# Recurrent attention and two feed-forward layers on one core: feed-forward in parts of 256 tokens, begun after two blocks of attention

## The edit

The feed-forward goes in 24 parts of 256 tokens (12 for each layer). A step is now two slices of the hidden columns for 256 tokens, so it has 18 matmuls up and 18 down of the same shape as before. Two blocks of attention come before the first step, the second of them in the banks of acc; ScalarE copies their first state. The other 22 are spread over layer 1, with the attention's matmuls of a step in front of its up products. A weight piece holds 256 hidden columns, six raw buffers take the place of three, and the low parts of w_in are mostly made by VectorE, those of w_out by GpSimd. All pieces of layer 1 are split in the first part (eight steps) and the slots just ahead of it. The gate writes its maximum back to hid (PSUM) in place of an SBUF tile, and up waits for the gate's end. The sums use half of acc's three banks and are copied out by one instruction at each part's end; x2 and the output have two buffers. GpSimd makes g_lo through all of layer 1. The last part is copied by ScalarE and VectorE and stored in three pieces.

The core of the diff, mostly the new lines:

```diff
-PIECES = 8
-FP = NF // PIECES
-PW = KD * FP * P
-RAWS = 3
+PARTS = BLOCKS // 2
+PT = 2 * P
+STEPS = NF // 2
+LAYER = PARTS * STEPS
+PW = KD * 2 * P
+RAWS = 6
 LAG = 2
 GB = 4
-AHEAD = 6
-HALVES = (slice(0, TOK // 2), slice(TOK // 2, TOK))
+WI, WO = 0, 1
+ORDER = [(WI, 0), (WI, 1), (WI, 2), (WO, 0), (WI, 3), (WO, 1), (WI, 4), (WO, 2),
+         (WI, 5), (WO, 3), (WI, 6), (WO, 4), (WI, 7), (WO, 5), (WO, 6), (WO, 7)]
+PIECES = len(ORDER)
...
-        x_hi = sb("x_hi", [P, 2, KD, TOK], F32R)
-        x_lo = sb("x_lo", [P, 2, KD, TOK], F32R)
+        x_hi = sb("x_hi", [P, 2, KD, PT], F32R)
+        x_lo = sb("x_lo", [P, 2, KD, PT], F32R)
         act_v = sb("act_v", [P, 2, TOK])
-        act_t = sb("act_t", [P, TOK])
         g_f = sb("g_f", [P, 2, TOK])
         g_hi = sb("g_hi", [P, GB, TOK], F32R)
         g_lo = sb("g_lo", [P, GB, TOK], F32R)
-        o_sb = sb("o_sb", [P, KD, TOK])
-        x2_in = qk_in[:, 0:KD * TOK].rearrange("p (k t) -> p k t", k=KD)
+        o_sb = sb("o_sb", [P, 2, KD, PT])
+        x2_in = qk_in[:, :].rearrange("p (r c) -> p r c", r=2)[:, :, 0:KD * PT]
...
+        def bank(n, j):
+            return acc[:, j, :] if n == 1 else att[:, j, :]
+
+        def before(n):
+            return n - 1 if n > 2 else 0
+
...
+        def by_pool(m):
+            return ORDER[m % PIECES][0] == WO or m < 2
+
+        def lo_count(m):
+            return sum(1 for i in range(m + 1) if by_pool(i) == by_pool(m))
...
+            u = PARTS - 1
+            sp.wait_ge(act_copied, 1)
+            sp.dma_start(out[u][:, 0:PT], o_sb[:, u % 2, 0, :]).then_inc(out_stored[u % 2], 16)
+            sp.wait_ge(dve_copied, 1)
+            sp.dma_start(out[u][:, PT:2 * PT], o_sb[:, u % 2, 1, :]).then_inc(out_stored[u % 2], 16)
+            sp.wait_ge(act_copied, 2)
+            sp.dma_start(out[u][:, 2 * PT:3 * PT], o_sb[:, u % 2, 2, :]).then_inc(out_stored[u % 2], 16)
...
+            gain_step(1)
+            split_lo(piece(0, WI, 0))
+            split_lo(piece(0, WI, 1))
+            gain_step(2)
+            for G in range(LAYER):
+                n = G // 4 + 2
+                if n + 1 < BLOCKS:
+                    if G % 4 == 1 and n + 1 >= B:
+                        decay_step(n + 1)
+                    if G % 4 == 2:
+                        gain_step(n + 1)
+                if G < STEPS:
+                    split_lo(piece(0, WO, G))
+                if G >= LAYER - STEPS + 3:
+                    split_lo(piece(1, WO, G - LAYER + STEPS - 3))
+                lo_step(G)
+            for j in range(STEPS - 3, STEPS):
+                split_lo(piece(1, WO, j))
...
+            def first_state_step(n):
+                act.wait_ge(kv_done, n + 1)
+                new = state[:, n]
+                kv = bank(n, 2)[:, 0:PAIRS * HEADW].rearrange("d (g e) -> d g e", g=PAIRS)
+                nc.scalar.activation(new[0:HALF, :, 0:32], kv[0:HALF, :, 0:32], ACT.Copy).then_inc(state_added, 1)
+                nc.scalar.activation(new[HALF:P, :, 32:64], kv[HALF:P, :, 0:32], ACT.Copy).then_inc(state_added, 1)
+                nc.scalar.activation(new[:, :, 64:96], kv[:, :, 32:64], ACT.Copy).then_inc(state_added, 1)
 
...
+            def out_step(part):
+                act.wait_ge(down_done, STEPS * (part + 1))
+                if 2 <= part < PARTS + 2:
+                    act.wait_ge(x2_stored[part % 2], 16 * (part // 2))
+                elif part >= PARTS + 2:
+                    act.wait_ge(out_stored[part % 2], 16 * ((part - PARTS) // 2))
+                nc.scalar.activation(o_sb[:, part % 2, :, :], acc[:, :, 0:PT],
+                                     ACT.Copy).then_inc(out_copied, 1)
...
+            split_hi(act, 0)
+            k_step(1)
+            split_hi(act, 1)
+            first_state_step(0)
+            x_step(0)
+            first_state_step(1)
+            x_step(1)
+            split_hi(act, 2)
+
+            for G in range(2 * LAYER):
+                part, j = divmod(G, STEPS)
+                n = G // 4 + 2
+                if G:
+                    hi_step(G - 1)
+                if G % 4 == 3 and n < BLOCKS:
+                    x_step(n)
+                if j == 2 and part:
+                    out_step(part - 1)
+                v_step(G)
+                if G % 4 == 0 and n < LAST:
+                    k_step(n)
+                if G < 6:
+                    split_hi(act, 3 + 2 * G)
+                    split_hi(act, 4 + 2 * G)
+                if G == 6:
+                    split_hi(act, PIECES - 1)
+                if 0 <= G - (LAYER - STEPS + 3) < STEPS:
+                    split_hi(act, piece(1, WO, G - (LAYER - STEPS + 3)))
+                if 0 <= G - (LAYER - STEPS) < STEPS:
+                    split_hi(act, piece(1, WI, G - (LAYER - STEPS)))
+                if j == 3 and PARTS <= part + 1 < 2 * PARTS:
+                    x2_step(part + 1)
+            hi_step(2 * LAYER - 1)
+            last = (2 * PARTS - 1) % 2
+            act.wait_ge(out_stored[last], 16 * (PARTS // 2 - 1))
+            act.wait_ge(last_down, 1)
+            nc.scalar.activation(o_sb[:, last, 0, :], acc[:, 0, 0:PT],
+                                 ACT.Copy).then_inc(act_copied, 1)
+            act.wait_ge(last_down, 3)
+            nc.scalar.activation(o_sb[:, last, 2, :], acc[:, 2, 0:PT], ACT.Copy).then_inc(act_copied, 1)
 
...
+            def gate_step(G):
+                dve.wait_ge(v_ready, G + 1)
+                nc.vector.tensor_tensor(hid[:, G % 2, :], hid[:, G % 2, :], act_v[:, G % 2, :],
+                                        ALU.max).then_inc(t_ready, 1)
+                dve.wait_ge(t_ready, G + 1)
+                if G >= 2:
+                    dve.wait_ge(g_lo_ready, G - 1)
+                nc.vector.scalar_tensor_tensor(g_f[:, G % 2, :], act_v[:, G % 2, :], 1.0, hid[:, G % 2, :],
+                                               ALU.min, ALU.mult).then_inc(g_ready, 1)
...
             scan_h(0)
             scan_g(0)
             kh_step(0)
+            scan_h(1)
+            scan_g(1)
+            kh_step(1)
             dve.wait_ge(pool_consts, 5)
-            for n in range(B):
-                scan_h(n + 1)
-                mask_step(n)
-                scan_g(n + 1)
-                kh_step(n + 1)
-                add_step(n)
-                x_step(n)
-
-            for T in range(TILES - 1):
-                for s in range(NF):
-                    gate_step(T, s)
-                    n = B * (T + 1) + s // 4
-                    if s % 4 == 0 and n + 1 < BLOCKS:
+            mask_step(0)
+            mask_step(1)
...
+            for G in range(LAYER):
+                n = G // 4 + 2
+                if G % 4 == 0:
+                    gate_step(G)
+                    if n + 1 < BLOCKS:
                         scan_h(n + 1)
-                    if s % 4 == 1:
-                        if n + 1 < BLOCKS:
-                            scan_g(n + 1)
+                if G % 4 == 1:
+                    if n < BLOCKS:
                         mask_step(n)
-                    if s % 4 == 2:
-                        if n + 1 < BLOCKS:
-                            kh_step(n + 1)
-                        if n < LAST:
-                            add_step(n)
-                    if s % 4 == 3:
+                    gate_step(G)
+                    if n + 1 < BLOCKS:
+                        scan_g(n + 1)
+                if G % 4 == 2:
+                    if n < LAST:
+                        add_step(n)
+                    gate_step(G)
+                    if n + 1 < BLOCKS:
+                        kh_step(n + 1)
+                if G % 4 == 3:
+                    if n < BLOCKS:
                         x_step(n)
-            dve.wait_ge(g_lo_ready, (TILES - 1) * NF)
-            for s in range(NF):
-                gate_step(TILES - 1, s)
-                if s:
-                    lo_step(TILES - 1, s - 1)
-                if s == 6:
-                    x2_step(TILES)
-            lo_step(TILES - 1, NF - 1)
-            for T in range(TILES, 2 * TILES):
-                for s in range(NF):
-                    leaky_step(T, s)
-                    if s:
-                        lo_step(T, s - 1)
-                    if s == 6 and T < 2 * TILES - 1:
-                        x2_step(T + 1)
-                lo_step(T, NF - 1)
+                    gate_step(G)
+                if G < 6:
+                    split_lo(piece(0, WI, G + 2))
+                if G > LAYER - STEPS:
+                    split_lo(piece(1, WI, G - 1 - (LAYER - STEPS)))
+                if G == LAYER - STEPS + 3:
+                    x2_step(PARTS)
+            split_lo(piece(1, WI, STEPS - 1))
+            dve.wait_ge(g_lo_ready, LAYER)
+            for G in range(LAYER, 2 * LAYER):
...
+            def up(G):
+                part, j = divmod(G, STEPS)
+                if G >= 2:
+                    pe.wait_ge(g_ready, G - 1)
+                if part in (0, PARTS):
```

(191 more changed lines are left out.)

301 lines of the change are left out of this document (104 added, 197 removed).

## The program it belongs to

```python
for t in range(S):
    state = alpha[:, :, t, :, None] * state + np.einsum('bhd,bhe->bhde', k[:, :, t], v[:, :, t])
    y[:, :, t] = np.einsum('bhd,bhde->bhe', q[:, :, t], state)
x = y.transpose(0, 2, 1, 3).reshape(B * S, H * D)

h = x @ w_in                       # layer 1, 384 -> 2048
g = np.where(h >= 1, h, np.where(h <= -1, 0.0, (h + 1) ** 2 / 4))
x2 = g @ w_out                     # 2048 -> 384

h = x2 @ w_in2                     # layer 2
g = np.maximum(0.01 * h, h)
out = g @ w_out2
```

## Where the time went without the edit

| | before |
|---|---|
| median of 3 runs | 935.36 us (934.25 to 937.79) |
| the profiled execution: time, span | 934.75 us, 932.7 us |
| TensorE busy | 900.8 us (97%), 8784 matmuls |
| VectorE, ScalarE, GpSimd busy | 532.5, 299.8, 233.0 us |
| waits of TensorE's acc products for VectorE's g_lo, whole run | 5.9 us in 7 waits, 5.1 of it between 470 and 530 us |
| first 50 us, mean of one: scan_h, its reciprocal, scan_g, k by h | 1.345, 0.181, 1.879, 0.973 us |
| first 50 us, mean of one: q gain (GpSimd), mask (two a block), x_hi, x_lo | 1.544, 0.686, 0.491, 0.548 us |
| first 50 us: VectorE's wait for the first gates (alpha) | 4.0 us |
| first 50 us: 80 score matmuls of five blocks | 9.5 us |
| g_lo on VectorE, mean over the run (112 of them) | 0.849 us |
| gate's last product (128x512, both operands in SBUF), mean over the run | 1.369 us |
| weight split, 128x768: ScalarE's high, GpSimd's low part | 0.836, 2.009 us |

### Its profile

How to read it: one execution, slowest core, us unless ns; L and a number is a source line. 1 busy time by engine, 2 the same in 40 slices (tenths; PEclk the granted TensorE clock), 3 DMA queues, 4 the chain that set the end, 5 groups by cost and what they waited for, 6 DMA issues and landing times.

```text
span 932.7 us, 20476 instructions
## 1 busy us (share of the span) xinstructions
PE 900.8 (97%) x8784; PEld 875.6 (94%) x8784; DVE 532.5 (57%) x650; ACT 299.8 (32%) x515; POOL 233.0 (25%) x165
## 2 busy tenths in 40 slices
PE   4699999999999999999999899999999999999997
PEld 3599999999999999999999899999999999999997
DVE  7697968776786888587578543333333333332322
ACT  2343233223323222322344342332332332332322
POOL 4587633333343433333233210000000000000000
PEclk8799999999999999999999999999999999999999
DMA  6633211311211121210123200100200100100000
GB/s 227 197 125 109 97 47 47 106 55 47 81 57 47 47 81 47 80 69 1 69 69 121 100 2 2 68 1 1 68 2 1 69 1 1 70 1 1 35 1 35
DMA packets 21113, 53.27 MB, mean 57 GB/s; under 512 B 2336, under 2 KB 2336, under 8 KB 21024
## 3 DMA queue, kind: packets, MB, share of 16 engines
q1 hardware_dynamic: 21024, 51.98, 17.1%
HBM read 42.53 MB, written 9.44 MB: 56 GB/s over the span
## 4 chain that ended last, share of the span: by engine, by line
PE 93%; DVE 3%; issue 1%; ACT 0%; ACTq 0%; DVEq 0%
PE acc L552 44%; PE hid L536 41%; PE att L598 4%; PE att L575 3%; DVE g_lo L464 1%; PE att L585 1%; PE att L563 1%; DVE qk_in L401 0%; DVE x_lo L438 0%; DVE act_t L446 0%; DVE g_t L395 0%; ACT o_sb L339 0%; DVE score L409 0%; ACT act_v L300 0%; DVE state L424 0%
## 5 line engine op out<-in xcount | busy, mean ns | idle before, releaser
L552 PE MATMUL acc<-g_hi,wo_hi 128*128 128x256 f32 x1152 | 234.2, 285 | 5.9 <-DVE g_lo L464 5.9
L536 PE MATMUL hid<-x_hi,wi_hi 128*128 128x256 f32 x1152 | 226.1, 278 | 3.6 <-DVE x_lo L430 3.6
L552 PE MATMUL acc<-g_lo,wo_hi 128*128 128x256 f32 x1152 | 225.6, 277 | 0.0
L536 PE MATMUL hid<-x_hi,wi_lo 128*128 128x256 f32 x1152 | 225.3, 277 | 0.0
L552 PE MATMUL acc<-g_hi,wo_lo 128*128 128x256 f32 x1152 | 225.2, 277 | 0.0
L536 PE MATMUL hid<-x_lo,wi_hi 128*128 128x256 f32 x1152 | 225.0, 277 | 0.0
L457 DVE TENSOR_TENSOR g_f<-hid,act_v 128x512 f32<-128x512 f32 x96 | 66.4, 692 | 263.1 <-ACT act_v L303 263.1
L552 PEld LDWEIGHTS acc<-g_hi,wo_hi 128*128 128x128 f32 x1152 | 174.0, 189 | 16.0 <-DVE g_lo L464 8.8
L536 PEld LDWEIGHTS hid<-x_hi,wi_hi 128*128 128x128 f32 x1152 | 174.1, 188 | 4.5 <-issue 3.8
L552 PEld LDWEIGHTS acc<-g_hi,wo_lo 128*128 128x128 f32 x1152 | 174.5, 189 | 0.0
L552 PEld LDWEIGHTS acc<-g_lo,wo_hi 128*128 128x128 f32 x1152 | 174.4, 188 | 0.0
(11 more groups left out here) (45 smaller groups left out, 514.9 us busy)
## 6 DMA issues: line engine op xcount, KB each, us to landing
raw<-w_dram SPq DMA_DIRECT2D x32, 384.0 KB, 3.2
a_in<-alpha_dram SPq DMA_DIRECT2D x24, 258.5 KB, 3.8
qk_in<-k_dram SPq DMA_DIRECT2D x24, 256.0 KB, 2.8
qk_in<-q_dram SPq DMA_DIRECT2D x24, 256.0 KB, 2.7
v_in<-v_dram SPq DMA_DIRECT2D x24, 256.0 KB, 3.3
x_scratch<-o_sb SPq DMA_DIRECT2D x6, 768.0 KB, 4.8
qk_in<-x_scratch SPq DMA_DIRECT2D x6, 768.0 KB, 5.5
out_dram<-o_sb SPq DMA_DIRECT2D x6, 768.0 KB, 4.0
```

The source lines that it names most:

```text
L536: last = nc.tensor.matmul(hid[:, s % 2, part], wt[:, f, s * P:(s + 1) * P], x[:, T % 2, f, part], start=(f == 0 and n == 0 and part is HAL ...
L552: last = nc.tensor.matmul(acc[:, o, part], wt[:, s, o * P:(o + 1) * P], g[:, s % GB, part], start=(s == 0 and n == 0 and part is HALVES[0] ...
```

## On the chip

The kernel now needs 3.0% less time.

The changed kernel takes 907.43 us (median of 4 runs, 905.95 to 908.5) against 935.18 us of the kernel before (4 runs): ratio 0.9698, interval 0.9674 to 0.9722. The profiled execution has a span of 906.7 us against 932.7, so 26.0 us are to be explained.

What follows compares the result with a forecast made beforehand. The prediction took TensorE to bound the kernel once the feed-forward runs. Its terms were 935.4 - 8.5 (front) + 4 (splits) - 3 (middle) - 2 (end) + 1 (borders of parts) = 926.9, stated as 926 us, range 917 to 935.

Steps and rivals of the forecast that it cites:

- only idle time can be won: Whole kernel: TensorE bounds it and count and shape of its products stay, so the change can win only idle time.
- Border of the layers: Between 470 and 530 us: 5.1 of TensorE's 5.9 us of waits for VectorE's g_lo; 3 left, a gain of 3.
- Borders of parts: At 23 borders of parts: single-buffered sums with a copy cost 1 us.
- Front: Start of the kernel: first up product at 23.5 us in place of 40.96, 17.5 us earlier; net gain 8.5.
- a slow first stretch: First stretch of products after the front: slow, costing 0.5 us more.
- The two blocks that moved behind the start: Two attention blocks moved behind the first up product: they cost TensorE 4.2 us each.
- Squeezed splits in the first part: First layer's splits in some eight steps: VectorE some 6 us a step against TensorE's 5.3; six steps, 4 us lost.
- The relief from the gate through PSUM: First part: the gate's last product now reads PSUM, which may shorten the 4 us loss; 926 in place of 926.9.
- End: After the last product, 5.3 us before the end: copies on two engines and three smaller stores save 2 us.
- The forecast's way to the other side: VectorE and GpSimd block each other over 14 steps, 23 borders wait: 21 and 9 us lost, near 949; slower 0.07.

## Afterwards

### Why the prediction was wrong

It was right in the direction and too small in size: 926 us with 917 to 935 was forecast, and 907.4 came. Its terms, one by one.

**The main cause of the gain is what happens at borders**, 13.2 of the 26.0 us by which the profiled execution got shorter: 9.8 at the border of the two layers and 3.4 at the tile borders inside layer 2. The forecast had 3 won at the one and 1 lost at the other, 2 in sum. That is the step that failed, 11.2 of the 17.5 us that its sum was short. Behind it stands the premise that only idle time can be won because count and shape of the products stay. At the borders the same matmuls also ran slower, by restarts, by a lower clock and by a slower pace, which no idle time shows.

- *Border of the layers, 3 us forecast, 9.8 found.* The forecast took the 5.9 us of TensorE's waits for VectorE's g_lo as all that this place costs, and kept half of it. The changed kernel has no wait there at all. And the waits were not all: from start to start of the matmuls the seven took 7.1 us, the restart behind each 0.11 more (0.8 in all). Behind the longest, in which TensorE stood for 2.4 us, the granted clock was 0.57 from 526 to 530 us, at the lower of its two levels for most of it, which cost 1.6; the tile border there cost 0.2. With g_lo of this tile moved to GpSimd alone, the kernel before took 930.4 us in place of 936.1, and 6.1 us less at this border; with its down products lagging over the tile borders alone 928.4, and 4.0 us less there. The two together gave no clean measure, for a reason that stands under what stays open.
- *Borders of parts, 1 us lost forecast, 3.4 won in layer 2.* The forecast looked only at the new wait for the copy, which never came up (no wait of TensorE behind 41 us). It did not look at what the old borders cost: at three of the five in layer 2, three downs, three ups and the next down took 6.52, 6.36 and 2.22 us in place of 6.12, 6.12 and 2.04, at the other two 6.37, 6.12 and 2.28. The kernel before with the lag carried over its borders ran layer 2 in 375.36 us from its fourth step to its last, exactly as the changed kernel did, against 378.79. The 256-token parts are not needed for this; the unbroken alternation of up and down is.
- *Front, first up product 17.5 us earlier forecast, 20.47 found.* The sum of single durations gave 22.6 us for its start and was raised to 23.5; 20.49 came. Blocks 0 and 1 overlap more than a sum of durations allows: the scores of block 1 are done at 15.5 us, before the mix of block 0 ends at 17.4. With four blocks ahead the new order still started the first up product at 32.69 us in place of 40.96. In addition the forecast charged 0.5 us for a slow first stretch, and the kernel before was the one that had it (3.64 us for 18 matmuls at a granted clock of 0.62, against 2.37 at 1.00). The Trainium skill, page "TensorE: Matmul & The Clock Gate", section "What's actually happening", knows two clock states, 1.2 and 2.4 GHz, with the throttled one as the default; the trace agrees with falls to the lower one where TensorE idled.
- *The two blocks that moved behind the start, 8.4 us forecast, 9.3 found*: against the changed kernel with four blocks ahead the lead is 13.8 us at step 20 (of 192 steps of 18 matmuls up and 18 down) and 4.5 at step 99. In all, two blocks in place of four brought 4.5 us of the span; that kernel took 912.5 us.
- *Squeezed splits in the first part, 4 us lost forecast, 2.4 found.* A VectorE split took 1.75 us there on average (six), where up to 2.8 was forecast. TensorE waits 3.5 us for them, and the lead over the kernel before falls from 21.76 to 19.39 us between steps 0 and 20 (with four blocks ahead from 9.67 to 5.63, by 4.0). The mechanism was right, and the size was of the right order. The relief from the gate through PSUM was not: with the maximum in SBUF again the kernel took 909.1 us, a ratio of 0.9704 to the kernel before where the changed kernel has 0.9698. The 1.37 us that this product took before shrink to 0.76 even with both operands in SBUF, since it now mostly misses GpSimd's instructions: 13 of 96 overlap one, where 87 did. The Trainium skill, page "SBUF — State Buffer", section "Who interferes with whom", says that a VectorE instruction with two SBUF inputs contends with GpSimd instructions that read SBUF, and one with a single SBUF input does not. The trace agrees: the form with two inputs took 1.44 us where it overlapped such work and 0.69 where it did not, and the forms with one operand in PSUM 0.69 in both layers.
- *End, 2 us forecast, 2.7 found.* The last product is 2.6 us from the end in place of 5.3.

The forecast's way to the other side was also added up wrongly: with 21 and 9 us lost in place of 4, 3 won and 1, its own terms give 955 us and not 949. No border waited for the copy, and the first part lost 2.4 us.

**What stays open.** The gain at the borders was found by comparing traces and by each part alone. Both parts together in the kernel before took 941.8 us against 939.6; in the profiled execution the matmuls from 465 to 929 us ran at 0.118 us in place of 0.113. In every trace the pace changes only where the even row of products is broken, and between these two times that kernel has no break left. What makes a restart fall into this second pace is not known, and so neither whether the changed kernel could fall into it. A repeat without the wait for ScalarE's copy at 464 us, and one of the front's order with its alpha loads in time, were not run.

### What to carry to other kernels

Idle time understates a bad place, as the products behind a wait run slower too: take the start of one instruction per step from both traces and see where the lead grows. Alternate the kinds of product without a break over tile borders, and let the copy of the sums fall into the next tile's steps. Before starting work earlier, follow each load that it needs back to the place in the queue where it is asked for: with two blocks overlapped in the kernel before, VectorE stood 3.4 us for the gates of a later block, and the first up product came only 1 us earlier.

### What the runs showed of the hardware

Matmuls of one shape (128x128 weights, 256 columns, granted clock 1.00) ran at two steady paces: 0.113 us from start to start, or 0.118. The pace changed only at a break in the row of products. Slow were those behind the first down at three of five tile borders inside layer 2 (6.52 and 6.36 us for 54), and they were fast again behind the next break. One kernel without a break stayed slow from 465 to 929 us, where layer 2's same products in others went at the fast pace: 14.7 us in 92 steps. The Trainium skill, page "TensorE: Matmul & The Clock Gate", section "Wait — 56ns, not 53.3ns?", gives columns / 2.4 GHz + 2.5 ns for matmuls back to back, for 256 columns an estimate of 109 ns; here each matmul has a weight load of its own, and both paces measured lie above it.

Behind a wait of 2.4 us TensorE's granted clock was 0.57 over the next 4 us, and 17 matmuls took up to 0.214 us each: 1.6 us on top of the wait.

A VectorE product of two 128x512 SBUF tiles took 0.69 us where no elementwise instruction of GpSimd overlapped it and up to 1.98 us where one did.
